# Block-masked attention in front of two MLP stages: scores built once and transposed on TensorE, in place of scores built in both orientations

### What is the reference?

```python
def _attn_ref(q, k, v):                     # (4, 8, 576, 64) each: 32 heads
    scores = q @ k.T / sqrt(64)
    mask = block_i >= block_j               # blocks of 64 positions
    scores = where(mask, scores, -1e9)
    scores = scores - max(scores, axis=-1)
    attn = exp(scores)
    attn = attn / (sum(attn, axis=-1) + 1e-9)
    return attn @ v
```

### What was edited?

Work goes by pairs of heads, in a pipeline over three iterations. The scores are computed once. Their exponentials (with the maximum as ScalarE's bias and the row sum as its second result) are transposed on TensorE, 128x128 at a time, into PSUM; ScalarE and VectorE copy them to SBUF as `probT`. V is now stationary, 64 columns for each head, and `probT` streams; the two heads write the two halves of the partitions of one bank. The result is copied out, transposed back in five more TensorE transposes, and divided. Rounding moves from ScalarE to GpSimd (`split`), one low part from GpSimd to VectorE. All eight banks are shared by all kinds of tiles, and each TensorE step waits for the step that frees its bank. Layouts of V, of the mask and of the gather into `x_flat` follow. The diff, cut to its core (what is removed is in the listing above):

```diff
+        S_BANK = ((None, 7, 0, 4, 2), (None, 3, 5, 0, 1))
+        SMALL_BANK = 7
+        T_BANK = ((3, 6, 7, 4), (6, 5, 3, 2))
+        V_BANK = (6, 1)
+        OT_BANK = (4, 1)
...
+        def pe_scores(pe, p, h, t, free):
+            if not exists(p):
+                return
+            wait_operands(pe, p, h)
+            for semaphore, q in free:
+                after(pe, semaphore, q)
+            o = operand(p, h)
+            a = tile_start(t)
+            parts = [(0, S // 2), (S // 2, S)] if t == NT - 1 else [(0, max(width(t), 256))]
             for i, (c, d) in enumerate(parts):
+                for q, k in ((q_pair, k_pair), (q_mask, k_mask)):
+                    m = nc.tensor.matmul(psum[S_BANK[h][t] + i][:, 0:d - c], q[:, o, a:a + P], k[:, o, c:d],
...
+        def pe_small_scores(pe, p, free):
+            if not exists(p):
+                return
+            for h in range(2):
+                wait_operands(pe, p, h)
+            for semaphore, q in free:
+                after(pe, semaphore, q)
+            for h in range(2):
+                o = operand(p, h)
+                for q, k in ((q_pair, k_pair), (q_mask, k_mask)):
+                    m = nc.tensor.matmul(psum[SMALL_BANK][HD * h:HD * h + HD, 0:HD], q[:, o, 0:HD].bitcast(F32),
+                                         k[:, o, 0:HD].bitcast(F32), start=q is q_pair, stop=q is q_mask)
+            m.then_inc(s_small, 1)
+
...
+        def act_exp(act, p, h, t):
+            if not exists(p):
+                return
+            after(act, max_done[h][t], p)
+            after(act, recip_done, p - 2)
+            for g in ({4: 0, 3: 1, 2: 2, 1: 2}[t], 3):
+                after(act, t_done[h][g], p - 1)
+            c = column(h, t)
+            dst, src = prob[:, h, prob_start(t):prob_start(t) + width(t)], s_cols(h, t)
+            if t == NT - 1:
                 dst = dst.rearrange("p (a c) -> p a c", a=2)
...
+        def pe_transposes(pe, p, h, g, free):
+            if not exists(p):
+                return
+            for t in ((4,), (3,), (2, 1), (4, 3, 2, 1))[g]:
+                after(pe, exp_done[h][t], p)
+            if g == 1 and h:
+                after(pe, exp_small, p)
+            for semaphore, q in free:
+                after(pe, semaphore, q)
+            bank = psum[T_BANK[h][g]]
+            if g == 3:
+                for t in range(1, NT):
+                    a = prob_start(t) + P * t
+                    m = nc.tensor.transpose(bank[0:HD, P * t - P:P * t], prob[:, h, a:a + HD], ident[:, :])
+            else:
+                at = 0
+                for t in ((4,), (3,), (2, 1))[g]:
+                    for j in range(t):
+                        a = prob_start(t) + P * j
+                        m = nc.tensor.transpose(bank[:, at:at + P], prob[:, h, a:a + P], ident[:, :])
+                        at += P
+                if g == 1 and h:
+                    m = nc.tensor.transpose(bank[0:HD, at:at + P], prob[:, 0, 0:HD], ident[:, :])
+            m.then_inc(t_done[h][g], 1)
+
...
+        def move(eng, copy, p, h, g):
+            if not exists(p):
+                return
+            after(eng, t_done[h][g], p)
+            after(eng, pv_done[1], p - 1)
+            if g:
+                after(eng, pv_done[0], p - 1)
+            if p == 0:
+                eng.wait_ge(cleared, 1)
+            bank = psum[T_BANK[h][g]]
+            if g == 0:
+                m = copy(keys_of(h, tile_start(4), 4), bank[:, 0:4 * P].rearrange("p (j r) -> p j r", r=P))
+            elif g == 1:
+                m = copy(keys_of(h, tile_start(3), 3), bank[:, 0:3 * P].rearrange("p (j r) -> p j r", r=P))
+                if h:
+                    m = copy(probT[0:HD, :, 0:HD], bank[0:HD, 3 * P:4 * P].rearrange("p (h r) -> p h r", h=2))
+            elif g == 2:
+                copy(keys_of(h, tile_start(2), 2), bank[:, 0:2 * P].rearrange("p (j r) -> p j r", r=P))
+                m = copy(probT[:, h, tile_start(1):tile_start(1) + P], bank[:, 2 * P:3 * P])
+            else:
+                m = copy(half_keys(h, 0, HD), bank[0:HD, :].rearrange("p (t r) -> p t r", r=P)[:, :, HD:P])
+            m.then_inc(moved[h][g], 1)
+
...
+        def pe_values(pe, p, half, free):
+            if not exists(p):
+                return
+            s = p % 2
+            pe.wait_ge(load_v[s], 16 * (p // 2 + 1))
+            for h in range(2):
+                for g in ((1, 2, 3), (0, 1, 3))[half]:
+                    after(pe, moved[h][g], p)
+            for semaphore, q in free:
+                after(pe, semaphore, q)
+            a, b = ((0, SPLIT_COL), (SPLIT_COL, S))[half]
+            last = (2, 4)[half]
+            for j in range(last + 1):
+                q = max(a, P * j)
+                for h in range(2):
+                    m = nc.tensor.matmul(psum[V_BANK[half]][HD * h:HD * h + HD, q - a:b - a],
+                                         v_sb[:, s, j, HD * h:HD * h + HD],
+                                         probT[:, h, PT_STEP * j + q:PT_STEP * j + b], start=j == 0, stop=j == last)
+            m.then_inc(pv_done[half], 1)
+
+        def move_out(eng, copy, p, half):
+            if not exists(p):
+                return
+            after(eng, pv_done[half], p)
+            after(eng, ot_done, p - 1)
+            a, b = ((0, SPLIT_COL), (SPLIT_COL, S))[half]
+            copy(out_t[:, a:b], psum[V_BANK[half]][:, 0:b - a]).then_inc(out_done[half], 1)
+
+        def pe_out_rows(pe, p, free):
+            if not exists(p):
+                return
+            for half in range(2):
+                after(pe, out_done[half], p)
+            for semaphore, q in free:
+                after(pe, semaphore, q)
+            for t in range(1, NT):
+                nc.tensor.transpose(psum[OT_BANK[0]][:, P * t - P:P * t], out_t[:, tile_start(t):tile_start(t) + P],
+                                    ident[:, :])
+            nc.tensor.transpose(psum[OT_BANK[1]][0:HD, 0:P], out_t[:, 0:HD], ident[:, :]).then_inc(ot_done, 1)
+
...
+        def dve_normalize(dve, p):
+            if not exists(p):
+                return
             b, q = divmod(p, PPB)
+            after(dve, recip_done, p)
+            after(dve, ot_done, p)
+            if b > 1 and q == 0:
                 dve.wait_ge(xf_in, XF_DMAS[b - 2])
                 dve.wait_ge(folded, FOLD_STEPS * (b - 1))
...
+                def split(u):
                     p, h = divmod(u, 2)
+                    o = operand(p, h)
+                    pool.wait_ge(load_qk[h], 64 * (p + 1))
+                    if p > 1:
+                        for t in range(1, NT):
+                            after(pool, s_done[h][t], p - 2)
+                        after(pool, s_small, p - 2)
+                    nc.gpsimd.tensor_scalar(k_pair[:, o, :], k_raw[:, h, :], SCALE, 1.0, ALU.mult, ALU.mult
+                                            ).then_inc(rounded, 1)
+                    nc.gpsimd.tensor_scalar(q_pair[:, o, :], q_raw[:, h, :], 1.0, 1.0, ALU.mult, ALU.mult
+                                            ).then_inc(rounded, 1)
                     pool.wait_ge(rounded, 2 * u + 2)
                     nc.gpsimd.tensor_tensor(q_pair[HD:P, o, :], q_raw[HD:P, h, :],
...
+                for i in range(0, PAIRS + 2):
+                    act_exp(act, i - 2, 1, 1)
+                    act_exp(act, i - 2, 0, 3)
+                    act_exp(act, i - 2, 0, 2)
+                    act_exp(act, i - 2, 0, 1)
+                    act_exp(act, i - 2, 0, 4)
+                    move(act, copy, i - 2, 1, 1)
+                    move(act, copy, i - 2, 0, 2)
+                    move(act, copy, i - 2, 1, 3)
+                    move(act, copy, i - 2, 0, 3)
+                    act_exp(act, i - 1, 1, 3)
+                    act_small_exp(act, i - 1)
+                    move(act, copy, i - 2, 0, 0)
+                    act_exp(act, i - 1, 1, 4)
+                    move_out(act, copy, i - 2, 0)
+                    act_exp(act, i - 1, 1, 2)
 
...
+                for i in range(0, PAIRS + 2):
+                    dve_max(dve, i - 1, 1, 3)
+                    move(dve, copy, i - 2, 1, 2)
+                    dve_small_max(dve, i - 1)
+                    move(dve, copy, i - 2, 0, 1)
+                    dve_max(dve, i - 1, 1, 4)
+                    dve_recip(dve, i - 2)
+                    dve_max(dve, i - 1, 1, 2)
+                    dve_max(dve, i - 1, 0, 3)
+                    dve_max(dve, i - 1, 1, 1)
+                    dve_max(dve, i - 1, 0, 2)
+                    dve_low_keys(dve, i, 1)
+                    dve_max(dve, i - 1, 0, 1)
+                    move_out(dve, copy, i - 2, 1)
+                    dve_max(dve, i - 1, 0, 4)
+                    move(dve, copy, i - 1, 1, 0)
+                    dve_normalize(dve, i - 2)
+                    dve_low_keys(dve, i, 0)
...
+                for i in range(0, PAIRS + 2):
```

(219 more changed lines are left out.)

206 lines of the change are left out of this document (62 added, 144 removed).

### What did one profiled run look like?

One profiled execution on the slowest core, in us unless ns is written; L12 is line 12 of the kernel. 1 busy time (PEld: TensorE's weight loads), 2 busy tenths in 40 slices (PEclk: granted clock), 3 DMA queues, 4 the chain that ended last, 5 costly groups with the idle time before them and its releaser, 6 DMA issues.

```text
span 1183.0 us, 17391 instructions
## 1 busy us (share of the span) xinstructions
PE 1162.7 (98%) x6484; PEld 1022.7 (86%) x6484; DVE 368.6 (31%) x810; ACT 471.0 (40%) x902; POOL 661.8 (56%) x565
## 2 busy tenths in 40 slices
PE   4999999999999999999999999999999999999998
PEld 3888888876689999999999899598999989999997
DVE  2555555533363232322322221432212112121211
ACT  4444444421133443443444343344443444444332
POOL 4337474724356566666567566155556656655664
PEclk9999999999999999999999999999999999999999
DMA  9757575618010000000000043100000000000000
GB/s 220 172 149 190 150 183 144 143 36 274 1 46 1 1 2 1 1 1 1 0 0 0 0 125 125 36 1 1 27 1 27 1 1 27 0 27 0 27 1 27
DMA packets 58557, 64.02 MB, mean 54 GB/s; under 512 B 25777, under 2 KB 34995, under 8 KB 58493
## 3 DMA queue, kind: packets, MB, share of 16 engines
q1 hardware_dynamic: 58392, 62.85, 19.5%
q10 hardware_dynamic: 100, 0.32, 0.1%
HBM read 44.27 MB, written 4.72 MB: 41 GB/s over the span
## 4 chain that ended last, share of the span: by engine, by line
PE 96%; SPq 1%; DMA 1%; DVE 0%; ACT 0%; POOL 0%; issue 0%; POOLq 0%
PE scores_ps L419 34%; PE scores_ps L433 23%; PE bank L433 11%; PE bank L352 9%; PE scores_ps L324 5%; PE scores_ps L254 5%; PE scores_ps L1042 3%; PE scores_ps L448 1%; PE scores_ps L557 1%; PE scores_ps L1061 1%; DMA q_raw<-qT 1%; PE bank L1061 1%; PE scores_ps L1064 1%; SPq L620 0%; DMA batch_sel<-sel_tab 0%; PE bank L557 0%
## 5 line engine op out<-in xcount | busy, mean ns | idle before, releaser
L473 POOL TENSOR_TENSOR w_lo<-w_raw,w_hi 128x512 fp32r<-128x512 f32 x192 | 248.8, 1296 | 266.5 <-ACT w_hi L469 266.5
L504 DVE SCALAR_TENSOR_TENSOR h_lo<-scores_ps,h_hi 128x384 fp32r<-128x384 f32 x192 | 107.0, 557 | 545.3 <-ACT h_hi L500 545.3
L482 POOL TENSOR_TENSOR w_lo<-w_raw,w_hi 128x512 fp32r<-128x512 f32 x192 | 247.5, 1289 | 42.5 <-ACT w_hi L478 41.2
L419 PE MATMUL scores_ps<-inT_hi,w_hi 128*128 128x384 f32 x768 | 260.6, 339 | 0.0
L419 PE MATMUL scores_ps<-inT_hi,w_lo 128*128 128x384 f32 x768 | 258.7, 337 | 0.0
L419 PE MATMUL scores_ps<-inT_lo,w_hi 128*128 128x384 f32 x768 | 257.8, 336 | 0.0
L500 ACT ACTIVATE h_hi<-scores_ps 128x384 fp32r<-128x384 f32 x192 | 94.5, 492 | 265.2 <-PE scores_ps L419 265.2
L478 ACT ACTIVATE w_hi<-w_raw 128x512 fp32r<-128x512 f32 x192 | 121.0, 630 | 155.5 <-PE bank L433 155.5
L433 PE MATMUL scores_ps<-w_hi,h_lo 128*128 128x512 f32 x384 | 152.4, 397 | 0.0
L433 PE MATMUL scores_ps<-w_lo,h_hi 128*128 128x512 f32 x384 | 151.6, 395 | 0.0
L419 PEld LDWEIGHTS scores_ps<-inT_hi,w_hi 128*128 128x128 f32 x768 | 144.3, 188 | 7.2 <-issue 0.2
(11 more groups left out here) (104 smaller groups left out, 1469.5 us busy)
## 6 DMA issues: line engine op xcount, KB each, us to landing
k_raw<-kT SPq DMA_DIRECT2D x64, 144.0 KB, 3.0
q_raw<-qT SPq DMA_DIRECT2D x64, 144.0 KB, 3.0
v_sb<-v_tiles SPq DMA_DIRECT2D x32, 160.0 KB, 3.7
k_mask<-k_pair SPq DMA_DIRECT2D x32, 144.0 KB, 2.9
q_mask<-q_pair SPq DMA_DIRECT2D x32, 144.0 KB, 3.3
w_raw<-w1a SPq DMA_DIRECT2D x16, 256.0 KB, 5.4
w_raw<-w2a SPq DMA_DIRECT2D x16, 256.0 KB, 5.9
w_raw<-w1b SPq DMA_DIRECT2D x16, 256.0 KB, 2.7
```

What stands on the lines that cost most here:

```text
L419: m = nc.tensor.matmul(hid_ps[r][:, 0:CN], a[:, r, kd, :], b[:, parity, kd, :], start=kd == 0 and b is inT_hi and a is w1_hi, stop=kd == K ...
L473: nc.gpsimd.tensor_tensor(w1_lo[:, slab % 2, :, :], w1_raw[:, slab, :, :], w1_hi[:, slab % 2, :, :].bitcast(F32), ALU.subtract).then_inc(w ...
L482: nc.gpsimd.tensor_tensor(w2_lo[:, slab % 2, :], w2_raw[:, slab, :], w2_hi[:, slab % 2, :].bitcast(F32), ALU.subtract).then_inc(w2_lo_done, 1)
L504: nc.vector.scalar_tensor_tensor(h_lo[:, slab % 2, :], hid_ps[slab % 2][:, 0:CN], 0.0, h_hi[:, slab % 2, :].bitcast(F32), ALU.max, ALU.sub ...
```

### How long did it take before?

| | before |
|---|---|
| measured time, median of three | 1185.0 us |
| the profiled execution: its own time | 1184.84 us |
| its span | 1183.0 us |
| TensorE busy | 1162.7 us (98%) |
| VectorE busy | 368.6 us (31%) |
| ScalarE busy | 471.0 us (40%) |
| GpSimd busy | 661.8 us (56%) |
| granted TensorE clock in all stretches | 1.00 |
| first score matmul starts | 14.53 us |
| the Fourier stage's first matmuls start | 260.22 us |

### Faster or slower?

Change in run time: +8.0%.

The changed kernel takes 1280.29 us (median of four, 1277.03 to 1281.86) against 1184.86 us of the kernel before: a ratio of 1.0802, with a 95% interval of 1.0779 to 1.0826. The profiled execution has a span of 1275.2 us, 92.2 us more than before.

A forecast was written before the change was run, and what follows sets the result against it. TensorE was taken to bound the attention: fifteen periods of 13.7 us (206 us) plus 36 us make 242 us against 245.7 before. With 14 us taken off for possibly overlapping products, the forecast was 1167 us, range 1136 to 1205.

The forecast's parts named there:

- TensorE is the limit, so the question is TensorE's work per pair: Attention: TensorE, busy 127.57 of 128 us, sets the time, 15.0 us a pair before the change.
- 0.3 us for waits: Attention, TensorE: waits for banks add 0.3 us a pair, making 13.7 us against 15.0.
- VectorE, ScalarE and GpSimd have room: Attention: VectorE and ScalarE have room for the copies; GpSimd has the least, 8.5 us a pair before the change.
- about 14 us a pair: Attention, GpSimd: 8.5 us plus four roundings at 1.42 us each; a one-operand operation was expected to be cheaper.
- The sum: Attention: TensorE's work per pair of heads, its terms added up, 13.4 us before waits.
- wide scores: Attention, TensorE: scores computed once, 3200 columns for each head, 3.1 us a pair.
- small scores, 8 records: Attention, TensorE: the two 64-wide scores, 8 records, take 0.8 us a pair.
- 34 transposes: Attention, TensorE: 29 added transposes and 5 of the result, at 0.12 us each, 4.1 us a pair.
- product with V: Attention, TensorE: 3200 fp32 columns a pair at 1.7 ns each, 5.4 us if the heads run in turn.
- both heads' products might run at the same time: Product with V: overlap takes 2.7 us a pair, saving up to 43 us; a little less likely than not.
- a later start, the filling and the draining: Attention's start and end, where TensorE follows the chain from maximum to copy: an estimated 36 us beyond fifteen periods.
- The named way to a slower kernel: Attention: eight banks in a tight ring make TensorE wait for copies; pair 15.5 us or more, 1208 us; slower 0.26.

### Why was the prediction wrong?

**The outcome and its cause.** Forecast were 1167 us and a faster kernel; measured were 1280.29 us against 1184.86 before, 8% slower. The cause is the order of the input preparation, not the amount of work. The change gave the low part of the keys to VectorE, for the first head of a pair as the last step of VectorE's iteration. The sync engine's in-order queue waits for that step before it may overwrite the raw keys, and the copy that TensorE needs next stands behind that wait and four loads, so that TensorE stands still for about 8 us in nearly every pair. With this one step put first in VectorE's iteration, and nothing else altered, the kernel took 1140.63 us: 139.7 us less than the changed kernel, 44 us less than the kernel before.

**The step that failed: "TensorE is the limit, so the question is TensorE's work per pair", with 0.3 us for waits.** In the changed kernel a pair in the middle takes 20.76 us from one opening of its scores to the next (fifteen intervals average 20.9), where 13.7 were forecast. TensorE stands still for 8 us of it, and in 7.2 us of such a wait VectorE, ScalarE and GpSimd together are busy for 2.2 us. Busy shares were used to say that VectorE, ScalarE and GpSimd have room, and that was true (for GpSimd by more than forecast: about 14 us a pair counted four roundings at 1.42 us and did not take off the two low parts that went to VectorE; the roundings took 0.67 us each). But they say nothing of *when* in an iteration a step comes, and what waits for it. The code held this: the queue's loop waits for the low part of the keys of one head, then loads, and copies the next head only in the following turn, and in VectorE's loop the low part stands last. I followed TensorE's waits for banks and did not follow the queue's.

**The sum was too high, not too low.** The last pair of the changed kernel, which waits for no load, takes 10.72 us against the 13.4 forecast for TensorE's work. So the sum does not explain the slower kernel. By terms, from the chain through that pair:

| per pair | forecast | measured |
|---|---|---|
| wide scores | 3.1 us | 3.5 us |
| small scores, 8 records | 0.8 us | 0.4 us |
| 34 transposes | 4.1 us | 3.7 us |
| product with V | 5.4 us | 3.0 us |

The product with V makes most of the difference. That both heads' products might run at the same time was named, with a chance a little below one half. They do: with the low part early, the product takes 3.02 us, and with its loops swapped as well, so that one head follows the other, the same instructions take 4.95 us. The Trainium skill's page "TensorEngine Tiling (Array Packing)", section "Key Properties", says that different tiles of the array can load weights and multiply in parallel; the trace agrees, with a gain of 4.95 / 3.02 = 1.6 times.

Too much was also allowed for a later start, the filling and the draining: an estimated 36 us, where the first score came 6.7 us later and the last pair's opening stood 18.9 us before the Fourier stage, 25.6 us in all.

**The clock.** After the wait of 7.9 us before the pair at 212.73 us, TensorE's granted clock is at 0.50, its level of 1.2 GHz, for 3.9 us; over the first 3.9 us after the other waits it is 0.50 to 0.62. From the opening of that pair's scores to its last step this makes 12.6 us out of 10.7. The forecast had no term for it. The Trainium skill's page "TensorE: Matmul & The Clock Gate", section "HAM oscillation — how this bites in real kernels", describes such a case, a DMA wait after which the next block runs slow; the trace agrees, with 0.50 over the 3.9 us behind a wait of 7.9 us. The clock is a consequence of the wait: with the low part put first in VectorE's iteration most waits are gone, and it is 1.00 from 60 to 105 us.

**The two parts add up, in part by luck.** Fourteen of the fifteen intervals between openings end in such a wait. The pair above loses 20.76 - 10.72 = 10.0 us against the last one, 8.1 us of standing still (20.76 less 12.64 from opening to last step) and 1.9 us of low clock. Fourteen times that are 141 us, and moving the one step brought 139.7 us. That they come so close is luck: three of the waits were longer (13.8, 12.3 and, in the filling, 12.4 us), and with the step moved three waits of about 5 us were left. Opening by opening, the profiled executions took 313.4 us and 180.9 us from the first to the last, 132.5 us less, and the first score started 3.5 us earlier: that is the 136.0 us by which the two profiles differ.

**The named way to a slower kernel** had the right form, TensorE waiting for in-order engines in a tight ring, but the wrong ring: the banks of PSUM and the copies out of them. With the low part put first, two waits of 0.3 us each for a copy out of PSUM were all that TensorE had of that kind between 100 and 200 us. Its price, 1208 us, was also too little.

**What stays partly open.** Putting the copies ahead of the queue's wait, with VectorE's order as changed, gave 1209.59 us where 1160 to 1195 were expected. There the load of V stood behind the same wait: TensorE waited 25.4 us for it in 100 us, and the chain that ended last goes through it in every pair from 60 to 235 us. The queue also waited for GpSimd's rounding there, 20.8 us in the same 100 us; this wait isn't in that part of the chain, and what it costs was not tried.

### What carries over to other kernels?

Before summing the work of the busiest engine, follow each DMA queue as one more in-order engine: for every wait in it, ask which step of which engine releases it, where that step stands in its iteration, and what else is queued behind the wait. A step that frees an input buffer belongs as early in its engine's order as its data allow, and transfers for the present iteration belong ahead of waits for the next. A profile in which every engine idles at once, with one DMA landing at its end, can be the mark of such an order; the last iteration, which loads nothing, shows the period without it.

### What did the runs show of the hardware?

- Two fp32 products with 64 columns of stationary operand each, written to opposite halves of the partitions of one bank, overlap when they alternate (3.02 us for 32 records) and hardly or not when they follow by head (4.95 us, 1.5 ns a column).
- A transpose with 64 columns as its stationary operand costs what one with 128 does: 8 of them took 0.87 us and 9 of the others 0.98 us in the last pair, 0.11 us each.
- Row sums as ScalarE's second result are an instruction of their own, 0.20 us after each exponential.
- GpSimd rounds 128x576 with one operand in 0.67 us, while its 64x576 subtraction with two operands takes 1.41 us.
